# Fourteen folding pairs in the loop, a rewritten prologue, and a pair's TensorE work in the order of its array tiles

**Profile.** One profiled execution on the slowest core, in us unless ns is written; L12 is line 12 of the kernel. 1 busy time (PEld: TensorE's weight loads), 2 busy tenths in 40 slices (PEclk: granted clock), 3 DMA queues, 4 the chain that ended last, 5 costly groups with the idle time before them and its releaser, 6 DMA issues.

```text
span 701.7 us, 16107 instructions
## 1 busy us (share of the span) xinstructions
PE 678.1 (97%) x6029; PEld 607.2 (87%) x6030; DVE 397.5 (57%) x946; ACT 270.1 (38%) x596; POOL 166.1 (24%) x181
## 2 busy tenths in 40 slices
PE   5999999799999999999999999998989999999996
PEld 3777778599899899899899899887979989989894
DVE  6667777643237647457367388644628557265370
ACT  5465654532212122212113124325526556365341
POOL 2787767230000100100100201133030320302011
PEclk9999999999999999999999999999999999999998
DMA  9988876810310020020100360515456476375311
GB/s 275 236 234 229 222 210 169 232 28 1 121 46 0 1 45 0 10 35 0 42 3 0 81 228 7 160 36 191 164 189 212 150 247 221 124 242 189 128 34 39
DMA packets 46488, 83.87 MB, mean 120 GB/s; under 512 B 10858, under 2 KB 21100, under 8 KB 46320
## 3 DMA queue, kind: packets, MB, share of 16 engines
q1 hardware_dynamic: 41952, 72.26, 34.1%
q0 software_dynamic: 4496, 11.07, 5.0%
HBM read 73.83 MB, written 11.18 MB: 121 GB/s over the span
## 4 chain that ended last, share of the span: by engine, by line
PE 93%; DVE 2%; issue 1%; DMA 1%; ACT 1%; SPq 0%; POOL 0%; DVEq 0%; POOLq 0%
PE ps L828 29%; PE ps L947 16%; PE ps L939 15%; PE ps L870 14%; PE ps L704 6%; PE ps L767 3%; PE ps L746 2%; PE ps L729 2%; PE ps L750 2%; PE ps L779 1%; PE ps L719 1%; PE ps L929 1%; DMA w_r<-in_w3t 1%; PE ps L998 1%; DVE x_s L1340 0%
## 5 line engine op out<-in xcount | busy, mean ns | idle before, releaser
L828 PE MATMUL ps<-x_s,w_s 128*128 128x384 f32 x1152 | 203.4, 336 | 0.0
L828 PEld LDWEIGHTS ps<-x_s,w_s 128*128 128x128 f32 x1152 | 201.4, 189 | 0.6 <-issue 0.2
L947 PE MATMUL ps<-w_s,h_s 128*128 128x512 f32 x504 | 116.9, 391 | 0.9 <-DVE h_s L1340 0.9
L939 PE MATMUL ps<-x_s,w_s 128*128 128x256 f32 (+2 forms) x768 | 110.0, 303 | 3.3 <-issue 2.8
L939 PEld LDWEIGHTS ps<-x_s,w_s 128*128 128x128 f32 x768 | 108.4, 190 | 4.9 <-issue 3.7
L947 PEld LDWEIGHTS ps<-w_s,h_s 128*128 128x128 f32 x504 | 93.9, 188 | 20.3 <-DVE h_s L1340 1.1
L870 PE MATMUL ps<-w3o_s,h_s 128*128 128x512 f32 x432 | 101.0, 391 | 0.0
L870 PEld LDWEIGHTS ps<-w3o_s,h_s 128*128 128x128 f32 x432 | 80.4, 188 | 16.2
L1493 DVE CUSTOM_DVE_ANT_0 junk<-x_sb,wg 128x512 f32<-128x512 f32 x128 | 88.3, 690 | 4.1 <-DVE logits L1493 1.3
L1486 DVE TENSOR_TENSOR p_sb<-a_sb,ps 128x384 f32<-128x384 f32 x48 | 26.6, 555 | 107.3 <-ACT a_sb L1192 105.5
L609 POOL DMA_INDIRECT expert_lists<-entry,slot x18 | 19.9, 1103 | 280.2 <-DVE slot L1529 276.6
(11 more groups left out here) (149 smaller groups left out, 665.9 us busy)
## 6 DMA issues: line engine op xcount, KB each, us to landing
e_raw<-in_ew SPq DMA_DIRECT2D x16, 2048.0 KB, 8.4
qk_b<-in_qk SPq DMA_DIRECT2D x16, 582.0 KB, 4.8
v_b<-in_v SPq DMA_DIRECT2D x16, 288.0 KB
x_rows<-x_sb SPq DMA_DIRECT2D x18, 256.0 KB, 4.2
w_r<-in_w3t SPq DMA_DIRECT2D x16, 256.0 KB, 3.4
vw_b<-in_vwin SPq DMA_DIRECT2D x16, 240.0 KB, 3.4
vw_b<-in_vwin SPq DMA_DIRECT2D x16, 192.0 KB, 4.0
w_r<-in_wo SPq DMA_DIRECT2D x8, 256.0 KB, 5.8
```

The source lines that it names most:

```text
L828: mm = nc.tensor.matmul(ps[:, 2 * (f % 2) + w, 0:C], w_s[:, s, col:col + P], xs[:, r, k, :], start=(k == 0 and n == 0), stop=(k == KD - 1 ...
L939: mm = nc.tensor.matmul(ps[:, f % 2, 0:width], w_s[:, s, k * FF + f * P:k * FF + (f + 1) * P], x_s[:, r, k, c0:c0 + width], start=(k == 0 ...
L947: mm = nc.tensor.matmul(ps[:, 4 + m, :], h_s[:, s, f, P * m:P * (m + 1)], w_s[:, r, col:col + D], start=(f == 0 and n == 0), stop=(f == KF ...
```

**Old kernel.**

| what | before |
|---|---|
| median time | 700.9 us |
| profiled execution: its time, its span | 703.41 us, 701.7 us |
| mean granted TensorE clock | 0.992 |
| TensorE busy, 0 to 20 us | 12.13 us |
| TensorE busy, each 20 us from 40 to 120 us | 20.00 us |
| TensorE busy, 120 to 140 us | 16.12 us, clock 0.91 |
| TensorE busy, 140 to 160 us | 19.67 us, clock 0.91 |
| DMA share and rate, 0 to 20 us | 0.92, 269 GB/s |
| DMA share and rate, 60 to 80 us | 0.86, 234 GB/s |
| VectorE, ScalarE, GpSimd busy, 60 to 80 us | 14.48, 12.19, 15.64 us |
| twelve products of 384 columns (L828), from 149.71 us | 2.37 us |

**Task.**

```python
# attention, q, k, v: (4, 8, 576, 64); factor = 4
out_d = sm_attn(mean4(q), mean4(k), mean4(v))        # 144 averaged positions
out_local = sm_attn(q, k, v, mask=abs(i - j) < 4)    # a band of 7 keys
x = (repeat4(out_d) + out_local).reshape(2304, 512)
# dense step, F = 1024
h = (x @ w1) * (x @ w2) @ w3
x2 = h @ w_out                                       # (2304, 512)
# experts: the best of 8 for each token
out = gate * relu(x2 @ ew1[e]) @ ew2[e]
```

**Patch.** The loop folds in fourteen pairs; one block of the fold stands ahead of it in place of two. The load of the first q and k goes ahead of all others; the loads of the third and fourth half wait for a used buffer. In the prologue the first scores go ahead of the first fold. In a pair, TensorE's order changes from means scores (64x64 tiles), band scores (64x32), fold (128x128), band values (64x64), transposes (128x128), means values (128x64), transposes to band scores, means scores, band values, means values, transposes, fold, transposes. ScalarE and VectorE follow. The straight code of pairs 12 and 13 goes. The first products read the common buffer x_s, which lies over the q and k buffers, in place of one of their own. w2 comes in quarters of half its rows by half its columns, the first after half 15 of the fold, the second after half 16. Where the two buffers of v4 lie changes too.

```diff
@@ SyncE @@
             def next_half(i, b, f):
-                sp.wait_ge(s_half, i + 3)
+                sp.wait_ge(s_half, i + 1)
...
+            load_qk(0, 0)
             load_half(0, 0, 0)
             for i in range(HK):
                 load_wo(i)
-            load_qk(0, 0)
             load_half(0, 1, 1)
             for i in range(HK, KF):
                 load_wo(i)
-            load_half(1, 0, 2)
-            load_half(1, 1, 3)
             load_qk(1, 1)
-            load_v4(0, 0)
-            load_vw(0, 0)
             next_qk(2, 0)
             sp.wait_ge(s_half, 1)
-            load_half(2, 0, 0)
-            load_v4(1, 1)
-            load_vw(1, 1)
+            load_half(1, 0, 0)
+            load_vw(0, 0)
+            load_v4(0, 0)
             next_qk(3, 1)
             sp.wait_ge(s_half, 2)
-            load_half(2, 1, 1)
+            load_half(1, 1, 1)
+            load_vw(1, 1)
+            load_v4(1, 1)
...
             def load_w2(q):
-                cols = slice(W2_W * q, W2_W * (q + 1))
-                sp.dma_start(w2_r[:, :, cols], w2[:, cols].rearrange("(k p) f -> p k f", p=P)).then_inc(s_w2raw[q], 16)
+                h, cols = q % 2, slice(W2_W * (q // 2), W2_W * (q // 2 + 1))
+                sp.wait_ge(s_half, NHALF - 1 + h)
+                sp.dma_start(w2_r[:, KD // 2 * h:KD // 2 * (h + 1), cols],
...
@@ TensorE @@
             def scores(i, b, n):
+                scores_local(i, b, n)
                 scores_means(i, b)
-                scores_local(i, b, n)
 
             def pair(i, b, n, ahead=2, fold=True):
                 if ahead == 2:
                     scores(i + 2, b, n + 1)
+                values_local(i, b, n)
+                values_means(i, b)
+                if ahead:
+                    transposes(i + 1, 1 - b, (0,))
                 if fold:
                     if b == 0:
-                        pe.wait_ge(s_foldfree, n + 2)
-                    pe.wait_ge(s_w3lo, i + 3)
+                        pe.wait_ge(s_foldfree, n + 1)
+                    pe.wait_ge(s_w3lo, i + 1)
                     settled(pe)
-                    half_fold(n + 2, b, b, FOLD_BANK)
-                values_local(i, b, n)
-                if ahead:
-                    transposes(i + 1, 1 - b, (0,))
-                values_means(i, b)
+                    half_fold(n + 1, b, b, FOLD_BANK)
                 if ahead:
                     transposes(i + 1, 1 - b, (1, 2))
 
+            scores(0, 0, 0)
             pe.wait_ge(s_w3lo0, 1)
             half_fold(0, 0, 0, 5, first=True)
-            scores(0, 0, 0)
             pe.wait_ge(s_w3lo0, 2)
             half_fold(0, 1, 1, 5, first=True)
-            pe.wait_ge(s_w3lo, 1)
-            half_fold(1, 0, 2, 6)
+            scores(1, 1, 0)
             pe.wait_ge(s_const, 1)
             transposes(0, 0, (0, 1, 2))
-            scores(1, 1, 0)
-            pe.wait_ge(s_w3lo, 2)
-            half_fold(1, 1, 3, 6)
-            with pe.Fori(0, KF - 2) as j:
+            with pe.Fori(0, KF - 1) as j:
                 for b in range(2):
                     pair(2 * j + b, b, j)
-            for i in range(2 * KF - 4, PAIRS - 2):
-                pair(i, i % 2, i // 2, fold=False)
...
-            product_half(0, 0, 0, x0_s)
+            product_half(0, 0, 0)
             values_local(i, 0, i // 2)
+            values_means(i, 0)
             transposes(i + 1, 1, (0,))
+            pe.wait_ge(s_dexp, PAIRS + 1)
+            product_half(0, 1, 0)
+            transposes(i + 1, 1, (1, 2))
             pe.wait_ge(s_foldfree, KF)
-            pe.wait_ge(s_w2lo, 1)
-            product_half(0, 0, 1, x0_s)
-            values_means(i, 0)
-            transposes(i + 1, 1, (1, 2))
-            pe.wait_ge(s_dexp, PAIRS + 1)
-            product_half(0, 1, 0, x0_s)
+            pe.wait_ge(s_w2lo, 2)
+            product_half(0, 0, 1)
             values_local(i + 1, 1, i // 2)
...
@@ ScalarE @@
                 if ahead == 2:
+                    exp_local(i + 2, b)
                     exp_means(i + 2, b)
-                    exp_local(i + 2, b)
+                take_means(i)
+                if ahead:
+                    copy_transposes(i + 1, (0,))
                 if w3:
 
                     w3_hi(1 - b, n + 1 + b)
-                if fold and b == 1:
-                    fold_hi(n + 2, FOLD_BANK)
+                if first_columns:
+                    act.wait_ge(s_vm, PAIRS)
+                    act.wait_ge(s_sl, PAIRS)
+                    chunk_hi(0)
                 if piece:
                     piece_hi(i, b, n)
-                if ahead:
-                    copy_transposes(i + 1, (0,))
-                take_means(i)
+                if fold and b == 1:
+                    fold_hi(n + 1, FOLD_BANK)
                 if ahead:
                     copy_transposes(i + 1, (1, 2))
...
@@ VectorE @@
             def softmax(i, b):
+                max_local(i, b)
                 max_means(i)
-                max_local(i, b)
-                norm(i, s_dnorm, pd[b][:], NW, ND, SD, 1)
+                norm_local(i, b)
...
                 if ahead:
                     softmax(i + 2, b)
-                    norm_local(i + 2, b)
-                if fold and b == 1:
-                    fold_lo(batch * 2 + (hp // 2 + 2), FOLD_BANK)
+                    norm_means(i + 2, b)
                 combine(i, hp, batch)
+                if first_columns:
+                    chunk_lo(0)
+                if fold and b == 1:
+                    fold_lo(batch * 2 + (hp // 2 + 1), FOLD_BANK)
...
             w3_lo(0, 0)
-            for i in range(HK):
-                wo_lo(i)
-            w3_lo(1, 1)
-            wo_lo(HK)
-            max_means(0)
             dve.wait_ge(s_band, 7)
             dve.wait_ge(s_plzero, 2)
             max_local(0, 0)
-            wo_lo(HK + 1)
-            wo_lo(HK + 2)
-            wo_lo(HK + 3)
-            norm(0, s_dnorm, pd[0][:], NW, ND, SD, 1)
+            wo_lo(0)
+            max_means(0)
+            wo_lo(1)
+            wo_lo(2)
+            wo_lo(3)
+            w3_lo(1, 1)
+            for i in range(HK, KF):
+                wo_lo(i)
             norm_local(0, 0)
+            norm_means(0, 0)
...
```

More of the change, by code:

```diff
@@ L94, in attention_moe_kernel @@
     W2 = KD * F
-    W2_Q = KD
-    W2_W = F // W2_Q
+    W2_Q = 4
+    W2_W = F // 2
     HK = KF // 2
@@ L127, in attention_moe_kernel @@
     qk_b = [at(f"qk_b{b}", [P, 2, SP_], F32, AT + 4672 * b) for b in range(2)]
-    vw_b = [at(f"vw_b{b}", [QW + KV, NH, 2, D2], F32, AT + 9344 + 5120 * b) for b in range(2)]
-    v4_b = [at(f"v4_b{b}", [HD, 2, FACTOR, D2], F32, AT + 19584 + 4096 * b) for b in range(2)]
+    v4_b = [at(f"v4_b{b}", [HD, 2, FACTOR, D2], F32, AT + (9344, 23680)[b]) for b in range(2)]
+    vw_b = [at(f"vw_b{b}", [QW + KV, NH, 2, D2], F32, AT + 13440 + 5120 * b) for b in range(2)]
     ptl = at("ptl", [KR, NH, P], F32, AT + 27776)
@@ L144, in attention_moe_kernel @@
     pd = [at(f"pd{b}", [P, ND, SD], F32, (TMP + 9440, FIX + 2304)[b]) for b in range(2)]
[L146 to L150, removed]
+    W3_AT = (TMP + 11168, FIX + 4032)
+    w3_s = [at(f"w3_s{b}", [P, 2, HK, P], F32R, W3_AT[b]) for b in range(2)]
+    w3_r = [at(f"w3_r{b}", [P, HK, P], F32, W3_AT[b] + 2048) for b in range(2)]
     up = at("up", [P, SD], F32, TMP + 15264)
@@ L248, in attention_moe_kernel @@
         s_wo = [sem(f"s_wo{i}") for i in range(KF)]
-        s_w3 = [sem(f"s_w3_{i}") for i in range(4)]
+        s_w3 = [sem(f"s_w3_{i}") for i in range(2)]
         s_wohi, s_wolo = sem("s_wohi"), sem("s_wolo")
@@ L407, in load_w2 @@
             def load_w2(q):
-                cols = slice(W2_W * q, W2_W * (q + 1))
-                sp.dma_start(w2_r[:, :, cols], w2[:, cols].rearrange("(k p) f -> p k f", p=P)).then_inc(s_w2raw[q], 16)
+                h, cols = q % 2, slice(W2_W * (q // 2), W2_W * (q // 2 + 1))
+                sp.wait_ge(s_half, NHALF - 1 + h)
+                sp.dma_start(w2_r[:, KD // 2 * h:KD // 2 * (h + 1), cols],
+                             w2[KD // 2 * P * h:KD // 2 * P * (h + 1), cols].rearrange("(k p) f -> p k f", p=P)
+                             ).then_inc(s_w2raw[q], 16)
             with sp.Fori(1, KD) as j:
@@ L414, in _ @@
                     next_qk(i + 2, b)
-                    next_half(i, b, j + 2)
+                    next_half(i, b, j + 1)
                     next_v(i, b)
@@ L422, in _ @@
                     next_qk(i + 2, i % 2)
-                if i + 4 < NHALF:
-                    next_half(i, i % 2, i // 2 + 2)
+                if i + 2 < NHALF:
+                    next_half(i, i % 2, i // 2 + 1)
                 next_v(i, i % 2)
-                if i in (PAIRS - 3, PAIRS - 2):
-                    sp.wait_ge(s_half, NHALF)
-                    for q in range(2 * (i - PAIRS + 3), 2 * (i - PAIRS + 4)):
+                if i >= PAIRS - 2:
+                    for q in range(2 * (i - PAIRS + 2), 2 * (i - PAIRS + 3)):
                         load_w2(q)
```

(140 more changed lines are left out.)

**Estimate beforehand.** TensorE was taken to set the time up to the end of attention. Gains of 2.5 us (prologue), 1.5 (loop) and 2.5 (end of attention) sum to 6.5: 700.9 less 6.5 is 694.4, given as 695 us, range 689 to 702.

**Outcome.** About level: a run takes 0.48% less time than it did.

The kernel became slightly faster: 698.62 us median (696.75 to 702.0, 20 runs) against 701.76 us before (698.59 to 705.02, 20 runs). The ratio is 0.9952, with a 95% interval of 0.9936 to 0.9968, about 3.4 us (the two medians differ by 3.1 us). The profiled execution after spans 696.0 us; the one before spans 701.7 us.

What follows compares the result with a forecast made beforehand.

Steps and rivals of the forecast that it cites:

- the prologue: Before the loop: first fold block ends some 3 to 4 us earlier, 1 us given back; 2.5 us gained.
- the end of attention: Behind the loop: the 1.48 us wait for a copy and some slow clock go; 2.5 us gained.
- the order of the tiles: In the loop: TensorE changes tile shape less often; 0.1 us on a pair of 8.04 us, 1.5 us in all.
- Where the idle time went: At the loop's end: the 2.69 us wait on issue follows it and stays at the new end.
- The slow clock: At attention's end: some goes, as twelve products took 3.90 us there, 2.37 us later; within the 2.5 us gained.
- The way to the other side: In the loop: ScalarE waits for w3, fourteen pairs each lose 0.8 us, about 706 us; slower by over 1%: 0.15.

**Why the prediction was right in direction and wrong in size.**

The forecast was 695 us, 5.9 us faster; measured were 3.4 us by the ratio. The kernel is faster because the new order saves 0.47 us in each settled pair and the end of attention is free of waits; most of it, 8.2 us, is given back in the first pair of the loop. That is the main cause of the outcome being small: TensorE stands still for 4.22 us inside a row of matmuls that wait for no data, because its next instructions arrive late behind full data queues, and most of that pair runs at half clock.

That the total came near the forecast is luck. By the timelines of the two profiled executions, which differ by 5.7 us, four terms were off and partly cancelled: the prologue brought 0.1 us of 2.5 forecast, the order of the tiles 6.1 of 1.5, the end of attention about 7.8 of 2.5, and the first pair, which had no term, cost 8.2.

**Where the idle time went (the step that failed).** Behind the old loop TensorE waited 2.69 us on issue, which means for nothing that the profile shows. The prediction said that this wait would "stay at the new end", and gave the first pair neither a stop nor a slow clock. It did not stay: at the new end there is no gap, and the first three products, with the values of pairs 14 and 15, took 11.66 us instead of 13.37. A gap of the same kind came up in the first pair instead. In both kernels one 16 KB packet of instructions falls into the gap while the data queues are full (share 1.05 before, 0.95 after). With SyncE's next loads held back until pair 0's band values were done, the queues were empty (share 0.00), the same matmuls ran in one piece, and a gap of 2.93 us came in pair 1, once the loads were back.

The times of the packets, from narrow windows of the queues' view, explain the size of every gap. The place of a stop depends on the order of the instructions and not on the time:

| kernel | where TensorE stops | reaches it at, us | packet starts, lands, us | goes on at, us |
|---|---|---|---|---|
| before | pair 12, after 29 of 72 band values | 126.76 | 126.9, 128.0 | 129.45 |
| changed | pair 0, after 55 band values | 25.46 | 27.0, 28.2 | 29.68 |
| changed, two kinds of scores swapped | the same | 27.90 | 28.6, 29.7 | 31.04 |
| changed, loads held back | the same, does not stop | about 25.5 | 23.1, 24.0 | |
| the same kernel | pair 1, after 3 of 12 means scores | 33.29 | 33.8, 35.0 | 36.22 |
| changed, old order on TensorE alone | pair 0, after 42 band values | 36.61 | 34.6, 35.7 | 37.17 |
| changed, old order on TensorE and ScalarE | the same | 28.43 | 28.4, 29.5 | 30.99 |
| changed, jump moved behind the band values | pair 0, after 58 band values | 26.93 | 25.4, 26.7 | 28.07 |
| changed, two pairs written out ahead of the loop | the same | 28.34 | 26.5, 27.8 | 29.10 |
| the same kernel | pair 2, after 4 means scores | 53.84 | 53.0, 54.1 | 55.67 |

TensorE goes on 1.2 to 1.6 us after the packet has landed, in all nine stops. So a gap is as long as the packet comes too late for the place at which the instructions at hand end. That the packets are TensorE's own the profile does not say; the nine matches speak for it. Held-back loads alone brought the packet forward by 3.9 us (27.0 to 23.1 us, pair 0 beginning at the same time), so the full queues made the 4.22 us. The fold in front gave 0.56 us in one kernel and 2.56 in another because TensorE came 1.0 us after the landing in the first and 1.1 us before it in the second. What the jump adds is open: the stop in pair 1 has no jump near it, and with the jump moved behind the band values the gap was 1.13 us, but about half of the difference came from TensorE reaching the place later, and the kernel's ratio (0.9919 against 0.9952) has an overlapping interval.

The Trainium skill, on its page "Runtime: NRT & Kernel Launch", section "Instruction fetch mechanics", says that instructions come in blocks of 16 KiB (256 instructions) by DMA, in sequence, and that a taken branch out of the window forces a fetch. The packets of 16 KB agree, and so does the distance between two places: from the 55th band value of pair 0 to the third means score of pair 1 are 123 matmuls with as many weight loads, 246 instructions without the semaphore and register ones, which the profile leaves out. In the changed kernel the packet before that second place had landed at 35.5 us, ahead of TensorE, and it does not stop there. No fetch shows for the settled loop's jumps back: none from 45 to 136 us. The page calls the cost "mostly hidden"; here, with full queues, it was 4.22 us and is not hidden.

**The slow clock.** The prediction counted some slow clock won at the end and none lost at the start. Pair 0 took 16.49 us against 7.59 for the others, 8.9 us more: 4.22 us of gap, 1.22 us of waiting for ScalarE's exponentials, and 3.5 us left for matmuls at half clock (a fold of twelve took 5.06 us instead of 3.0). The gap is not needed for a slow clock: with the gap gone the clock fell to 0.50 all the same, 2 us after a stretch of 2 us in which TensorE was busy for 0.74 us. But the gap makes it longer: 10.2 us at half clock in the changed kernel, 6.8 with the gap of 1.13 us (the fold still took 4.73 us), 3.4 without a gap (3.94 us). Pair 0 took 16.49, 13.33 and 10.56 us in these three. What the clock would need to stay up no run shows.

**The order of the tiles.** The mechanism was right and its size was off. The prediction put 0.1 us on a pair, 1.5 us in all, for want of a row that prices a change of shape. Measured are 8.06 us before and 7.59 after, 0.47 us on each pair. With the old order alone put back, on TensorE and ScalarE, a pair took 8.05 us; with only the two kinds of scores swapped, one change of shape more, 7.72. A pair has seven changes of shape in the old order and four in the new: 0.48 / 3 = 0.16 us for each, and the swap alone gave 0.15. The Trainium skill, on its page "TensorEngine Tiling (Array Packing)", section "Key Properties", says that a change of the tiling mode drains TensorE. The trace agrees in that each change costs time, 0.15 to 0.16 us here; a drain itself is nothing that the profile shows. Over the thirteen pairs after the first this is 6.1 us (13 x 0.47), against 1.5 forecast.

**The prologue.** The prediction gave it 2.5 us, for the first fold block was to end 3 to 4 us earlier. It ended 0.4 us earlier, at 17.9 us. The prediction took VectorE's low parts to be held up by the first pair's maxima alone. But each low part also needs raw weights and ScalarE's high part. The weights now land behind q and k, so that the first high part starts 1.6 us later (5.32 against 3.72 us), and ScalarE's exponentials now stand among the high parts and held VectorE for 1.17 us. At 10.5 us VectorE had three of ten low parts done, where it had five before; the other seven took 5.28 us in a row, from 11.67 us on. Up to the loop's first turn the gain at equal work was 0.1 us.

**The end of attention.** Forecast 2.5 us, measured 8.7 us over pairs 12 and 13 (7.0) and the stretch of the first three products (1.7). Of this 0.9 us is the new order of two pairs, counted above, which leaves about 7.8. The wait of 1.48 us for a copy went, as forecast, and the 2.69 us went too. The slow clock went whole: before, two stretches of 3.4 us ran at 0.50 (from 130.4 and from 140.6 us), which cost about 3.4 us together as an estimate, half of their length. The prediction had left about 1 us for the clock and nothing for the 2.69 us.

**The way to the other side** that the prediction named, each pair slowed by 0.8 us because w3 is asked for later, did not come: thirteen pairs after the first took 98.73 us, and TensorE was busy for 98.31 of them.

**What to carry to other kernels.**

When a kernel's instructions or loads move, its waits on issue move too. Look for a packet on the instruction queue near each such wait, and at how full the data queues are there. Dense rows of small matmuls use up instructions quickly (72 matmuls in 1.3 us, where a fold's twelve take 3.0), and a fetch behind full queues cost up to 4.22 us here, plus the slow clock that may follow. To see whether a wait is a late fetch, hold the next loads back for that stretch alone. Put work of one tile shape side by side on TensorE, but move the orders of the engines that feed and drain it along: the same order on TensorE alone cost 0.8 us a pair (8.87 against 8.05) when ScalarE's did not follow.

**What the hardware showed that was not expected.**

- An engine can stop in the middle of a row of 72 matmuls with all data at hand, for 4.22 us, in the presence of one 16 KB packet of instructions and a DMA share of 0.95; with the share at 0.00 the same row ran without a stop. In nine such stops in eight kernels TensorE went on 1.2 to 1.6 us after the packet had landed.
- A change of tile shape cost 0.15 to 0.16 us on TensorE, by two separate comparisons (one change and three).
- The granted clock fell to 0.50, the 1.2 GHz level, at 26.0 us with no wait longer than 1.26 us on TensorE since 17 us: 2 us with 0.74 us of work, then 2 us without a pause, then half clock.
